# Loads of q and k moved to just behind the placements of k, and zero fills moved from the sync engine to GpSimd

**Trace summary.** One profiled execution on the slowest core, in us unless ns is written; L12 is line 12 of the kernel. 1 busy time (PEld: TensorE's weight loads), 2 busy tenths in 40 slices (PEclk: granted clock), 3 DMA queues, 4 the chain that ended last, 5 costly groups with the idle time before them and its releaser, 6 DMA issues.

```text
span 968.8 us, 13766 instructions
## 1 busy us (share of the span) xinstructions
PE 842.5 (87%) x4600; PEld 772.3 (80%) x4600; DVE 530.0 (55%) x1007; ACT 426.2 (44%) x814; POOL 319.8 (33%) x385
## 2 busy tenths in 40 slices
PE   1869788797799979999999999049999999999994
PEld 1869678697698758888888887039999999999983
DVE  1768577586597695544454444414545645545520
ACT  0657476575587524444444443113433433433310
POOL 6646647648555380000000000360224123132231
PEclk9989898898899989999999999559999999999997
DMA  5665755755653543222332220455547456465120
GB/s 155 169 183 140 188 157 123 214 177 116 201 154 95 192 154 107 87 91 84 98 98 88 88 87 12 174 209 164 166 146 214 152 167 190 144 209 168 42 75 25
DMA packets 60040, 133.34 MB, mean 138 GB/s; under 512 B 9400, under 2 KB 12728, under 8 KB 59984
## 3 DMA queue, kind: packets, MB, share of 16 engines
q1 hardware_dynamic: 52016, 114.20, 39.8%
q0 software_dynamic: 7680, 18.18, 5.7%
q10 hardware_dynamic: 288, 0.25, 0.1%
HBM read 80.87 MB, written 27.40 MB: 112 GB/s over the span
## 4 chain that ended last, share of the span: by engine, by line
PE 74%; issue 8%; POOL 7%; DVE 5%; DMA 2%; ACT 2%; SPq 2%; POOLq 0%; ACTq 0%; DVEq 0%
PE banks L1038 66%; PE banks L1075 4%; POOL q_pair_l L654 1%; PE banks L1280 1%; PE banks L1267 1%; DVE wi_l L1384 1%; SPq L428 1%; ACT probs L853 1%; DVE g_l L1384 1%; DMA xs<-x_sorted 1%; POOL o_sum L710 1%; POOL q_raw L644 1%; POOL q_pair_h L650 1%; DVE pT_l L1384 1%; POOL x_sorted L786 1%
## 5 line engine op out<-in xcount | busy, mean ns | idle before, releaser
L1038 PE MATMUL banks<-xT_h,experts 128*128 128x400 f32 x512 | 144.2, 346 | 1.2 <-DVE xT_l L1384 1.2
L1038 PE MATMUL banks<-hT_h,experts 128*128 128x400 f32 x448 | 120.1, 349 | 0.0
L803 POOL DMA_INDIRECT out_dram<-y_sb,put_at x32 | 41.4, 1293 | 202.7 <-DVE y_sb L1696 152.3
L1423 DVE TENSOR_SCALAR_CACHE_REDUCE probs<-banks 128x768 f32<-128x768 f32 x96 | 91.9, 957 | 26.5 <-PE banks L1038 23.7
L853 ACT ACTIVATE probs<-probs,neg_max 128x768 f32<-128x768 f32 x96 | 90.8, 946 | 26.1 <-DVE probs L1423 25.5
L862 ACT CAST pT_h<-banks 128x384 fp32r<-128x384 f32 x192 | 83.5, 483 | 42.3 <-PE banks L1075 41.9
L1384 DVE SCALAR_TENSOR_TENSOR pT_l<-banks,pT_h 128x384 fp32r<-128x384 f32 x192 | 97.3, 548 | 4.3 <-ACT pT_h L862 3.9
L1038 PEld LDWEIGHTS banks<-xT_h,experts 128*128 128x128 f32 x512 | 96.1, 190 | 1.6 <-DVE xT_l L1384 1.5
L786 POOL DMA_INDIRECT x_sorted<-x_all,sl_lo x12 | 12.1, 1006 | 256.6 <-DVE sl_hi L1624 253.3
L983 ACT ACTIVATE hT_h<-banks 128x400 fp32r<-128x400 f32 x56 | 28.3, 506 | 151.2 <-PE banks L1038 151.2
L1075 PE MATMUL banks<-ident,probs 128*128 128x128 f32 x576 | 83.9, 284 | 12.3 <-DVE pT_l L1384 12.1
(11 more groups left out here) (202 smaller groups left out, 1867.6 us busy)
## 6 DMA issues: line engine op xcount, KB each, us to landing
stage_all<-in_moe_w_dram SPq DMA_DIRECT2D x56, 512.0 KB, 3.7
wi_raw<-in_moe_w_in_dram SPq DMA_DIRECT2D x48, 256.0 KB, 2.8
wo_raw<-in_moe_w_out_dram SPq DMA_DIRECT2D x48, 256.0 KB, 2.6
x_sorted<-empty_row SPq DMA_DIRECT2D x7, 1548.0 KB, 6.7
xs<-x_sorted SPq DMA_DIRECT2D x16, 403.1 KB
k_hh<-k_pair_h SPq DMA_DIRECT2D x32, 192.0 KB
stage_all<-in_moe_w_dram SPq DMA_DIRECT2D x4, 1024.0 KB, 6.3
q_raw<-in_q_dram SPq DMA_DIRECT2D x8, 384.0 KB, 8.3
```

Source lines behind the costliest of these rows:

```text
L803: return nc.gpsimd.indirect_dma_start(out=out, out_offset=bass.IndirectOffsetOnAxis(ap=at, axis=0), in_=src, in_offset=None, bounds_check= ...
L1038: ins = mm(o, lhsT, rhs, start=first and n == 0, stop=last and n == len(pairs) - 1)
L1423: nc.vector.tensor_scalar(probs[i].rearrange("p (h n) -> p h n", h=2), banks[:, g % 2 * 2:g % 2 * 2 + 2, 0:HALF], MASKED, None, ALU.min, A ...
```

**Timings so far.**

| | before |
|---|---|
| median of the runs | 970.77 us |
| profiled execution | 970.77 us |
| its span | 968.8 us |
| mean granted TensorE clock | 0.945 |
| TensorE matmuls, busy | 842.5 us (87%) |
| VectorE, busy | 530.0 us (55%) |
| ScalarE, busy | 426.2 us (44%) |
| GpSimd, busy | 319.8 us (33%) |
| sync engine's DMA queue: moved, share of 16 engines | 114.20 MB, 39.8% |
| GpSimd's DMA queue: moved, share of 16 engines | 18.18 MB, 5.7% |

**Computes.**

```python
# attention: q, k, v (2, 8, 768, 64), proj (64, 6)
q_bits = (einsum('bhsd,dk->bhsk', q, proj) > 0)      # k_bits likewise
mask = bucket(q_bits)[..., :, None] == bucket(k_bits)[..., None, :]
scores = where(mask, scale * q @ k.T, -1e9)
attn_out = softmax(scores) @ v
# dense layer: x (1536, 512), w_in (512, 2048), w_out (2048, 512)
h = x @ w_in
x1 = (h * clip(h + 3, 0, 6) / 6) @ w_out
# experts: w1 (8, 512, 1024), w2 (8, 1024, 512)
noisy = x1 @ w_gate + log1p(exp(x1 @ w_noise)) * noise
for e, k in experts x 2:                              # the two largest of noisy per token
    out[mask] += top2_w[mask, k] * (relu(x1[mask] @ w1[e]) @ w2[e])
```

**Patch.** The placing of the bits of q becomes a function of its own. In each pair the loads of q and k for the pair after next are issued between the placements of k and those of the bits of q; before, they were the last thing of the pair, behind the fills. In the prologue the loads of pair 1 are issued in the same place, ahead of the bits of pair 0. The fills leave the sync engine's program in attention (8 pairs, each a fill of up to 6 tiles of 128 rows of `x_sorted` and one of `out`) and are issued by GpSimd behind each of the four `split_chunk` (11 tiles at a time), and `load_chunk` no longer waits for them. The amount of data filled is the same.

```diff
--- before.py
+++ after.py
@@ -440,6 +440,8 @@
             def place_k(n, pair):
                 sp.wait_ge(k_split, pair + 1)
                 place(n, ((k_hh, 0, k_pair_h), (k_hh, D, k_pair_h), (k_lm, 0, k_pair_l)))
+
+            def place_q_bits(n, pair):
                 sp.wait_ge(bits_ready, 2 * pair + 2)
                 place_bits(n, q_hm, bits, 0)
 
@@ -458,21 +460,6 @@
                     sp.wait_ge(part_moved, 16 * u + 16)
                     sp.dma_start(main[D:P, :], o_odd[D:P, :]).then_inc(o_moved, 16)
 
-            FTILES = SLOTS // P
-            FILL = -(-FTILES // (2 * BODIES))
-            OUT_ROWS = TOK // (2 * BODIES)
-
-            def fill(m, r):
-                at = m * 2 + r
-                tiles = min(FILL, FTILES - FILL * at) if isinstance(m, int) else FILL
-                rows = x_sorted[bass.ds(at * (FILL * P), tiles * P), :]
-                sp.dma_start(rows.rearrange("(n p) d -> p n d", p=P),
-                             empty_row.rearrange("p (o d) -> p o d", o=1)
-                             .to_broadcast([P, tiles, ROW])).then_inc(zero_filled, 16)
-                sp.dma_start(out[bass.ds(at * OUT_ROWS, OUT_ROWS), :].rearrange("(p n) d -> p n d", n=2),
-                             empty_row[0:OUT_ROWS // 2, 0:DM].rearrange("p (o d) -> p o d", o=1)
-                             .to_broadcast([OUT_ROWS // 2, 2, DM])).then_inc(out_zeroed, 16)
-
             def load_all(pair):
                 load(q_raw, q_in, pair, q_loaded)
                 load(k_raw, k_in, pair, k_loaded)
@@ -483,9 +470,9 @@
             sp.wait_ge(pads_zeroed, 1)
             place_q(0, 0)
             place_k(0, 0)
+            load_all(1)
+            place_q_bits(0, 0)
             place_k_bits(0, 0)
-            load_all(1)
-            sp.wait_ge(const_ready, 1)
 
             def body(m):
                 for r in range(2):
@@ -508,14 +495,14 @@
                     moves(4)
                     if onward:
                         place_k(1 - r, pair)
+                        if not (isinstance(m, int) and 2 * m + r + 2 >= PAIRS):
+
+                            load_all(2 * m + (r + 2))
+                        place_q_bits(1 - r, pair)
                     moves(7)
                     if onward:
                         place_k_bits(1 - r, pair)
                     moves(10)
-                    fill(m, r)
-                    if onward and not (isinstance(m, int) and 2 * m + r + 2 >= PAIRS):
-
-                        load_all(2 * m + (r + 2))
 
             over_bodies(sp, body, BODIES - 3)
 
@@ -569,9 +556,7 @@
                 load_wo(nf, i)
                 if f is not None and f >= 2 and group == 0 and f < 6:
                     if f == 2:
-                        sp.wait_ge(zero_filled, 16 * 2 * BODIES)
                         sp.wait_ge(x0_low, 2 * PAIRS)
-                        sp.wait_ge(out_zeroed, 16 * 2 * BODIES)
                     load_chunk(f - 2)
 
             over_moe1(sp, moe1_step)
@@ -765,6 +750,20 @@
                 add_o(u)
                 low_x0(u)
 
+            FILLS = 4
+            FTILES = SLOTS // P
+            FILL = -(-FTILES // FILLS)
+            OUT_ROWS = TOK // FILLS
+
+            def fill(n):
+                tiles = min(FILL, FTILES - FILL * n)
+                nc.gpsimd.dma_start(x_sorted[n * FILL * P:(n * FILL + tiles) * P, :].rearrange("(n p) d -> p n d", p=P),
+                                    empty_row.rearrange("p (o d) -> p o d", o=1).to_broadcast([P, tiles, ROW])) \
+                    .then_inc(zero_filled, 16)
+                nc.gpsimd.dma_start(out[n * OUT_ROWS:(n + 1) * OUT_ROWS, :].rearrange("(p n) d -> p n d", p=P),
+                                    empty_row[:, 0:DM].rearrange("p (o d) -> p o d", o=1)
+                                    .to_broadcast([P, OUT_ROWS // P, DM])).then_inc(out_zeroed, 16)
+
             def split_chunk(n):
 
                 base = weights_at(0, 2 * (n // 2)) + (n % 2) * (EW // 2)
@@ -775,10 +774,12 @@
                 nc.gpsimd.tensor_tensor(low, stage[n % 2], high.bitcast(FP32), ALU.subtract) \
                     .then_inc(first_ready, 1)
 
+            pool.wait_ge(const_ready, 1)
             for n in range(4):
                 split_chunk(n)
-
-            pool.wait_ge(zero_filled, 16 * 2 * BODIES)
+                fill(n)
+
+            pool.wait_ge(zero_filled, 16 * 4)
             pool.wait_ge(x1_act, NT // 2)
             pool.wait_ge(x1_dve, NT // 2)
             pool.wait_ge(slots_ready, 1)
@@ -792,7 +793,7 @@
                     out=x_sorted, out_offset=bass.IndirectOffsetOnAxis(ap=sl_hi[:, t:t + 1], axis=0),
                     in_=x1_all[:, t, :], in_offset=None, bounds_check=SLOTS - 1).then_inc(high_scattered, 16)
 
-            pool.wait_ge(out_zeroed, 16 * 2 * BODIES)
+            pool.wait_ge(out_zeroed, 16 * 4)
 
             def gather(dst, at):
                 return nc.gpsimd.indirect_dma_start(
```

**Effect.** The edit saved 4.3% of the run time.

The changed kernel takes 930.75 us, the median of four runs (929.28 to 933.87), against 972.38 us before (four runs): a ratio of 0.957, 95% interval 0.9523 to 0.9617. It is 41.6 us faster. The profiled execution took 931.7 us, its span is 929.9 us, 38.9 us shorter than before, and the mean granted clock rose from 0.945 to 0.959.

A forecast was written before the change was run, and what follows sets the result against it. With GpSimd's waits for q gone, TensorE was to set the pace of attention. The gain was 53 - 4 - 5 + 1 = 45 us, giving 926 us, range 914 to 941.

The forecast's parts named there:

- All six waits of GpSimd for q go, and TensorE then sets the pace.: In attention: the six waits, 59.1 us in all, vanish; a pair takes 29.2 us, gaining 8.8 us each, 53 us.
- The allowance for little slack on VectorE and GpSimd and for later bits: In an attention pair: 29.2 us allowed over TensorE's 27.7, with VectorE busy 26.3 us, GpSimd 23.4, and k bits landing later.
- The bound of 27.7 us for TensorE alone: In a whole attention pair: 189 matmuls at the last pair's 0.146 us each make 27.7 us.
- The q load is late because it is issued last, behind the fill.: In each attention pair: sync issues q last, behind a 1548 KB fill of 6.7 us; q lands 8.3 us after issue.
- At the start, 4 us for loads ahead of the bits.: At kernel start: pair 1's loads, 768 KB, precede bits the first scores need; up to 8 us, 4 us taken.
- 5 us lost in the dense stage, as the weight loads are issued two steps ahead.: In the dense stage: about 63 us of fill traffic runs beside weight loads, mostly hidden; 5 us lost.
- Its way to a loss: In the dense stage: fills hold up weight loads their full 63 us while TensorE waits; about 984 us; chance of slower 0.03.
- 1 us back at the end of attention.: At the end of attention: 1 us regained as the fills leave attention.

**Why the prediction was right, and where a size was off.**

The main cause of the measured gain is that the load of q no longer comes late. Before, the sync engine issued it last in each pair of heads, behind zero fills of 1548 and 384 KB, and GpSimd waited 9.8 us for it six times, 59.1 us in all. With the loads issued early and nothing else changed, the waits are gone, a pair takes 28.8 us and not 38.0, and the kernel takes 916.94 us against 971.54 (ratio 0.9453). Moving the fills as well costs time: the full change takes 930.75 us. Of the 16.8 us between the two spans (929.9 and 913.1 us), 14.0 are in the dense stage, where the fills now run beside its weight loads.

- "All six waits of GpSimd for q go, and TensorE then sets the pace." Right. It is busy for 28.71 of 28.80 us of a pair, at a granted clock of 1.00 where it was 0.90. The forecast said 29.2 us and 53 us for six pairs. Over five pairs the period fell from 37.94 to 28.63 us (GpSimd's scaling of q starts at 63.82 and 253.50 us before, at 56.04 and 199.21 after), 9.3 us each, so about 56 us for six. The allowance for little slack on VectorE and GpSimd and for later bits was not needed. The bound of 27.7 us for TensorE alone was too low, as it took the mean time of one matmul from the last pair. In the changed kernel's chain of work six transposes take 0.66 us and eight products 1.40 us, so 0.110 and 0.175 us each. The stretch of the last pair has 66 transposes among 157 matmuls, that of a whole pair 75 among 192, since the 12 products with `proj` for the hash bits come on top; with these counts the two prices give 23.2 and 28.7 us, against 23.00 and 28.71 us measured.

```profile
142.03 1.40 PE banks L1039 x8
143.44 0.66 PE banks L1076 x6
```

- "The q load is late because it is issued last, behind the fill." Right, and the two can be told apart. With the fills moved to the dense stage and the load left last, GpSimd still waited 3.6 us in each pair, and 6.3 of the 9.8 us were gone. The fills were the larger part, the late place the smaller, and moving the load ahead of both removes all. The two parts of the change therefore overlap: the loads moved alone gain 54.6 us, the fills moved alone 29.0 us, both together 41.6 us.
- "At the start, 4 us for loads ahead of the bits." Right in kind, too high: 2.4 us (first scores at 28.32 and not 25.94 us). Two issues of 0.87 and 0.95 us account for 1.8 us, and the last bits landed 2.88 us after issue, not 2.26. With the old prologue the start is back at 25.87 us.
- "5 us lost in the dense stage, as the weight loads are issued two steps ahead." This is the term that was mis-sized: 13.0 us (from VectorE's third weight split to the last gates it was 281.2 us and is 294.2). Two steps ahead do not cover a weight load that takes 18.2 us instead of a median of 2.8 us, behind a chunk load of 1024 KB and beside fills of 2838 KB. The late weights also met slow splits: VectorE split two of them in 3.98 and 4.33 us and not 0.68, beside GpSimd's chunk splits, and TensorE waited 11.0 us for these two. In the first 60 us TensorE's idle time rose from 5.3 to 14.6 us and its mean granted clock fell from 0.94 to 0.83. With the fills left in attention the stage takes 280.2 us; with the fills behind all four chunk splits 284.4 us. So the fills cause the loss, and where they stand decides about 10 us of it; how much of that is late transfers and how much slow splits stays open. The forecast had the fills' traffic but did not count the four chunk loads and splits that stand in the same 40 us. It put that traffic at 63 us; 14.5 MB at 1548 KB (of 1024 bytes) in 6.7 us are 61 us, which changes nothing. Its way to a loss, in which TensorE waits for all of this traffic, did not come: in the first 60 us TensorE stood still for 9.3 us more than before, and no more behind them.
- "1 us back at the end of attention." It did not come: from VectorE's last but one product of the normalising to its third weight split it was 17.3 us (305.67 to 322.96) and is 17.6 us (252.06 to 269.69). At that seam the chain runs through the moves of the output and GpSimd's sums.

The sum of the forecast was 45 us. In the spans it is 56 - 2.4 = 53.6 us in attention, less 0.3 us at its end, 13.0 us in the dense stage and 1.3 us behind it, for which the forecast had no term: 39.0 us, against 38.9 us between the two spans. The two larger misses, 3 us more in the pairs and 8 us more lost in the dense stage, partly cancel. That the total came within 5 us is in this part luck.

The Trainium skill, "DMA: Bandwidth & Descriptors", section "Issuing engines are not separate DMA queues", says that transfers begun by the scalar, sync or GpSimd engine end up on the same 16 DMA engines and interleave. The trace agrees: from 270.8 to 370.8 us the fills on GpSimd's queue took 37.3% of the 16 engines' time and the loads on the sync engine's queue 34.6%, and the median landing time of a `wi_raw` load there rose from 2.8 to 5.0 us. Together the queues moved at most 420 GB/s in any 2.5 us, where the sync engine's queue alone had reached 408 GB/s before. Giving the fills to another issuer bought them no bandwidth of their own.

**What to carry to other kernels.**

When an engine waits for a load at the same place in every turn of a loop, look at what the issuing engine has in its program ahead of the load, and move the load to the first point where its buffer is free, before taking away traffic. Traffic that nothing waits for is better left in a stage in which the critical engine has its inputs early: here the fills cost nothing in attention at a DMA share of 0.81 and 13 us in the dense stage. A median landing time does not show the few late transfers that stop an engine; the chain of waits does.

**What the runs showed of the hardware.**

- In this kernel a short gap cost less than its length in proportion, a long one more. With GpSimd's wait at 3.6 us a pair was 2 us longer than without (30.6 against 28.6), with TensorE idle for 1.4 us and its clock at 1.00. With the wait at 9.8 us a pair was 9.3 us longer, TensorE idle for 7.1 us and its mean clock at 0.90, so that its busy time grew from 28.7 to 30.9 us as well. The mean hides two levels: behind the wait the granted clock was 0.50 (1.2 GHz) from 148.9 to 151.4 us, then 1.00 (2.4 GHz) from 153.8 us on. Behind the second late weight of the dense stage it was 0.50 too, from 323.7 to 327.0 us.
- VectorE's split of a weight, 0.68 us alone, took 5.09 us where it ran beside GpSimd's split of a chunk (4.92 us), in the kernels before and after alike: in the changed kernel it began at 282.51 us and ended at 287.60, just behind GpSimd's, which ended at 287.06. The Trainium skill, "SBUF — State Buffer", section "Who interferes with whom", says that a VectorE instruction with two SBUF inputs contends with a GpSimd instruction that reads SBUF. The trace agrees: VectorE's split has the weight and its high part as inputs, both in SBUF. No experiment here took the two apart.
- In the changed kernel GpSimd needed 1.1 to 1.4 us to issue a fill of 2838 KB and 0.8 us for the one of `out` behind it. These issues can reach VectorE: they put off GpSimd's first instruction on the next chunk, which then ran from 289.05 to 291.13 us, and VectorE's split of a weight beside it ended only at 291.67 us, after 4.15 us. In the kernel before, the same split took 2.39 us and ended at 342.95 us, again about 0.5 us behind GpSimd's instruction (340.06 to 342.42 us).
